# Score matmuls of two heads on separate halves of the TensorE rows

### What is the reference?

```python
def _attn_ref(q, k, v, n_global, n_local):
    B, H, S, D = q.shape                     # 2, 8, 768, 64; n_global 8, n_local 96
    scale = 1.0 / np.sqrt(D)
    scores = scale * np.matmul(q, k.transpose(0, 1, 3, 2))
    pos = np.arange(S)
    rel = pos[:, None] - pos[None, :]
    is_global = pos[None, :] < int(n_global)
    is_local = (rel >= 0) & (rel < int(n_local))
    keep = is_global | is_local
    dist = np.where(is_global & ~is_local, float(n_local), np.abs(rel).astype(np.float32))
    slopes = 2.0 ** (-8.0 * (np.arange(H, dtype=np.float32) + 1) / H)
    scores = np.where(keep, scores - slopes[:, None, None] * dist, -1e9)
    a = np.exp(scores - np.max(scores, axis=-1, keepdims=True))
    a = a / (np.sum(a, axis=-1, keepdims=True) + 1e-09)
    return np.matmul(a, v).astype(np.float32)

x = attn_out.transpose(0, 2, 1, 3).reshape(B * S, H * D)      # 1536 x 512
P = exp(x @ w_gate - max), 8 rounds of row and column normalisation
x = sum_e P[:, e:e+1] * (relu(x @ w1[e]) @ w2[e])             # 8 experts, 512 -> 1024 -> 512
h = x @ w_in;  y = (h * sigmoid(1.702 * h)) @ w_out           # 512 -> 2048 -> 512
```

### What does the change do?

The queries and keys of a head are taken from the 64 rows that belong to it. The loop over the split products now goes outside the loop over the two heads, so that their matmuls alternate. The scores of the heads of a pair lie in two banks, and those of two pairs in the same two banks. The scores of two pairs are issued together, in every other turn, where one pair was issued in each turn. VectorE waits for both pairs before it reads the first.

```diff
--- before.py
+++ after.py
@@ -236,6 +236,10 @@
         def combined(s):
             return 4 * (s - 1) if not isinstance(s, int) or s < MS else 4 * (s - 3)
 
+        def score_keys(h):
+
+            return bank[h // 4 * 2 + h % 2][:, :].rearrange("p (x s n) -> p x s n", x=2, s=2)[:, h // 2 % 2, :, :]
+
         def quarters(w, j):
             return w[:, j % 2, 0:4, :, :].rearrange("p (i h) k n -> p i (h k) n", i=2)
 
@@ -784,11 +788,11 @@
                 def biased(n, i, h):
 
                     blocks = slice(0, 2) if i else slice(1, 2)
-                    dve.wait_ge(s_sc, n * HP + h // 2 + 1)
+                    dve.wait_ge(s_sc, n * HP + h // 4 * 2 + 2)
                     dve.wait_ge(s_tr, n * HP + h // 2 + 1)
                     nc.vector.tensor_tensor_reduce(
                         out=score[:, h, blocks, :],
-                        in0=bank[h // 2][:, :].rearrange("p (a s n) -> p a s n", a=2, s=2)[:, h % 2, blocks, :],
+                        in0=score_keys(h)[:, blocks, :],
                         in1=bias[:, h, :, :] if i else bias0[:, h:h + 1, :],
                         scale=-SCALE, scalar=FLT_MAX, op0=ALU.add, op1=ALU.min,
                         accum_out=neg_max[:, i % 2, h:h + 1]).then_inc(s_tt, 1)
@@ -1244,28 +1248,29 @@
             pe.wait_ge(s_pad, 2)
             banded_pe = path(pe)
             with pe.If(banded_pe):
-                def scores(b, i, hp):
-
-                    pe.wait_ge(s_tt, (b * QT + i) * H + (2 * hp + 2))
+                def scores(b, i, two):
+
+                    pe.wait_ge(s_tt, (b * QT + i) * H + (4 * two + 4))
                     blocks = slice(0, 2) if i else slice(1, 2)
-                    if i >= DIRECT and hp == 0:
+                    if i >= DIRECT and two == 0:
                         pe.wait_ge(s_slo, b * (2 * QT - 2 * DIRECT) + 2 * (i - DIRECT + 1))
-                    for a in range(2 if i >= DIRECT else 0):
-                        (q_hi, k_hi), (q_lo, k_lo) = split_of(split_hi, i), split_of(split_lo, i)
-                        dst, head = bank[hp][:, a * 2 * P:(a + 1) * 2 * P], slice(a * P, (a + 1) * P)
-                        pe.matmul(dst, q_hi[:, hp, head], k_hi[:, hp, :], start=True, stop=False)
-                        pe.matmul(dst, q_hi[:, hp, head], k_lo[:, hp, :], start=False, stop=False)
-                        last = pe.matmul(dst, q_lo[:, hp, head], k_hi[:, hp, :], start=False, stop=True)
-                    for a in range(2 if i < DIRECT else 0):
-                        dst = bank[hp][:, :].rearrange("p (a s n) -> p a s n", a=2, s=2)[:, a, blocks, :]
-                        last = pe.matmul(dst, q_sb[:, i, hp, a, :],
-                                         k_sb[:, i, hp, :].rearrange("p (s n) -> p s n", s=2)[:, blocks, :],
-                                         start=True, stop=True)
-                    last.then_inc(s_sc, 1)
+                    (q_hi, k_hi), (q_lo, k_lo) = split_of(split_hi, i), split_of(split_lo, i)
+                    for hp in (2 * two, 2 * two + 1):
+                        for m, (q, k) in enumerate(((q_hi, k_hi), (q_hi, k_lo), (q_lo, k_hi)) if i >= DIRECT else ((None, None),)):
+                            for a in range(2):
+                                rows, head = slice(a * D, a * D + D), slice(a * P, (a + 1) * P)
+                                if i >= DIRECT:
+                                    last = pe.matmul(score_keys(2 * hp + a).rearrange("p s n -> p (s n)"),
+                                                     q[rows, hp, head], k[rows, hp, :], start=(m == 0), stop=(m == 2))
+                                else:
+                                    last = pe.matmul(score_keys(2 * hp + a)[:, blocks, :], q_sb[rows, i, hp, a, :],
+                                                     k_sb[rows, i, hp, :].rearrange("p (s n) -> p s n", s=2)[:, blocks, :],
+                                                     start=True, stop=True)
+                        last.then_inc(s_sc, 1)
 
                 pe.wait_ge(s_qk[0], 48)
-                for hp in range(AHEAD):
-                    scores(0, 0, hp)
+                for two in range(2):
+                    scores(0, 0, two)
                 with pe.Fori(0, B) as b:
                     def turn(i, hp):
 
@@ -1305,14 +1310,15 @@
                         if j + AHEAD == HP:
                             pe.wait_ge(s_pad, 4)
                             pe.wait_ge(s_qk[1], b * 48 + 48)
-                        if j + AHEAD < PAIRS:
-                            scores(b, (j + AHEAD) // HP, (j + AHEAD) % HP)
-                        else:
+                        at = j // 2 + 2
+                        if j % 2 and at < PAIRS // 2:
+                            scores(b, at // 2, at % 2)
+                        elif j % 2:
                             with pe.If(b):
                                 pass
                             with pe.Else():
                                 pe.wait_ge(s_qk[0], 96)
-                                scores(1, 0, j + AHEAD - PAIRS)
+                                scores(1, 0, at - PAIRS // 2)
                         for part in range(1, len(LOADS)):
                             if j - 1 == LOADS[part].start * HP:
                                 pe.wait_ge(s_v[part], b * 16 + 16)
```

### What did one profiled run look like?

How to read it: one execution, slowest core, us unless ns; L and a number is a source line. 1 busy time by engine, 2 the same in 40 slices (tenths; PEclk the granted TensorE clock), 3 DMA queues, 4 the chain that set the end, 5 groups by cost and what they waited for, 6 DMA issues and landing times.

```text
span 1400.8 us, 21153 instructions
## 1 busy us (share of the span) xinstructions
PE 1372.6 (98%) x7222; PEld 1248.4 (89%) x7222; DVE 883.9 (63%) x1652; ACT 503.7 (36%) x1016; POOL 412.8 (29%) x295
## 2 busy tenths in 40 slices
PE   5999999999999999999999999999999989999999
PEld 5997999888999999889999988899998878988888
DVE  8775867655556566555565655555656577566666
ACT  4784423522223333222333322223333245344332
POOL 5252022333222223332222233322223210223320
PEclk9998999999999999999999999999999998999999
DMA  8331000011000000110000011000000110000102
GB/s 241 99 113 62 1 31 31 31 46 46 31 31 30 30 31 30 45 45 31 30 30 31 30 40 44 36 30 30 31 30 31 47 44 1 31 31 31 46 15 91
DMA packets 23472, 60.70 MB, mean 43 GB/s; under 512 B 2656, under 2 KB 9824, under 8 KB 22368
## 3 DMA queue, kind: packets, MB, share of 16 engines
q1 hardware_dynamic: 23392, 59.80, 12.7%
HBM read 56.64 MB, written 3.15 MB: 43 GB/s over the span
## 4 chain that ended last, share of the span: by engine, by line
PE 96%; DVE 2%; issue 1%; ACT 0%; DMA 0%; ACTq 0%; DVEq 0%
PE bank L1454 16%; PE bank L1456 16%; PE bank L1455 16%; PE bank L1395 14%; PE bank L1398 14%; PE bank L1397 14%; PE bank L1295 3%; PE bank L1280 1%; PE bank L1261 1%; PE bank L1256 1%; PE bank L1257 1%; PE bank L1258 1%; PE bank L1240 0%; DVE bias L814 0%; PE bank L1228 0%
## 5 line engine op out<-in xcount | busy, mean ns | idle before, releaser
L1454 PE MATMUL bank<-w_hi,hid_hi 128*128 128x512 f32 x960 | 375.7, 391 | 6.8 <-DVE hid_lo L993 6.8
L1455 PE MATMUL bank<-w_lo,hid_hi 128*128 128x512 f32 x960 | 374.8, 390 | 0.0
L1456 PE MATMUL bank<-w_hi,hid_lo 128*128 128x512 f32 x960 | 374.7, 390 | 0.0
L1071 DVE SCALAR_TENSOR_TENSOR acc<-bank,prob,acc 128x512 f32<-128x512 f32 x336 | 252.1, 750 | 177.9 <-PE bank L1456 177.6
L397 POOL TENSOR_TENSOR w_lo<-raw_up,w_hi 128x1024 fp32r<-128x1024 f32 x40 | 97.4, 2436 | 807.2 <-ACT w_hi L427 807.2
L1395 PE MATMUL bank<-xT_hi,w_hi 128*128 128x384 f32 x704 | 238.7, 339 | 1.9 <-issue 1.8
L1397 PE MATMUL bank<-xT_lo,w_hi 128*128 128x384 f32 x704 | 237.5, 337 | 0.8 <-issue 0.8
L1398 PE MATMUL bank<-xT_hi,w_lo 128*128 128x384 f32 x704 | 238.2, 338 | 0.0
L513 ACT COPY spare<-bank 128x384 f32<-128x384 f32 x72 | 34.5, 480 | 527.5 <-PE bank L1398 527.5
L1454 PEld LDWEIGHTS bank<-w_hi,hid_hi 128*128 128x128 f32 x960 | 180.9, 188 | 43.0 <-issue 7.1
L1456 PEld LDWEIGHTS bank<-w_hi,hid_lo 128*128 128x128 f32 x960 | 180.9, 188 | 37.9
(11 more groups left out here) (136 smaller groups left out, 1677.9 us busy)
## 6 DMA issues: line engine op xcount, KB each, us to landing
raw_up<-w_up SPq DMA_DIRECT2D x40, 512.0 KB, 3.2
raw_dn<-w_down SPq DMA_DIRECT2D x40, 512.0 KB, 3.2
k_sb<-k_band SPq DMA_DIRECT2D x4, 1024.0 KB, 9.4
v_sb<-v_band SPq DMA_DIRECT2D x4, 1024.0 KB, 11.6
y<-acc SPq DMA_DIRECT2D x12, 256.0 KB, 2.1
q_sb<-qT SPq DMA_DIRECT2D x8, 256.0 KB, 6.7
q_sb<-qT SPq DMA_DIRECT2D x8, 128.0 KB, 3.0
k_sb<-k_band SPq DMA_DIRECT2D x2, 512.0 KB, 9.0
```

Of the source, the lines that this page charges most:

```text
L1071: last = nc.vector.scalar_tensor_tensor(out=acc[:, i, :], in0=y, scalar=share, in1=acc[:, i, :], op0=ALU.mult, op1=ALU.add)
L1454: pe.matmul(dst, hi, w2_hi[:, j % 2, f, :], start=(f == 0), stop=False)
L1455: pe.matmul(dst, hi, w2_lo[:, j % 2, f, :], start=False, stop=False)
L1456: last = pe.matmul(dst, lo, w2_hi[:, j % 2, f, :], start=False, stop=(f == 1))
```

### How fast was the old version?

| | before |
|---|---|
| measured time, median of 3 (lowest to highest) | 1398.8 us (1398.06 to 1400.87) |
| the profiled execution's own time | 1402.77 us |
| its span | 1400.8 us |
| PE / PEld busy | 1372.6 / 1248.4 us |
| DVE / ACT / POOL busy | 883.9 / 503.7 / 412.8 us |
| PE L1280, L1295 share of the chain that ended last | 1% / 3% |
| PE L1256, L1257, L1258, L1261 share of that chain | 1% each |

### What was predicted before the run?

TensorE was taken to bound attention; side-by-side score matmuls save at most 17 us (12.6 plus 4.4), about half counted on. About 8 us off 1398.8 us gives 1391 us, range 1385 to 1400 us.

### What happened to the run time?

Run time stayed within half a per cent, down by 0.46%.

The changed kernel takes 1394.53 us (median of 8 runs, 1391.59 to 1396.54), the kernel before 1401.18 us in the runs beside it (median of 8, 1398.06 to 1402.01). The ratio is 0.9954, with a 95% interval of 0.9941 to 0.9968: 4.5 to 8.3 us faster.

A forecast was written before the change was run, and what follows sets the result against it.

The forecast's parts named there:

- the ceiling: Score matmuls side by side: at most 17 us saved, 12.6 on 32 split-operand pairs and 4.4 on plain fp32 pairs.
- The main cause: Attention's score matmuls: two heads on different rows and banks may run side by side, saving up to 0.39 us per split pair.
- TensorE set the pace: Attention stage, about 35 to 110 us: TensorE is the bound, busy 14.98 of 15 us between 35 and 50 us.
- my reason: Attention: ScalarE and VectorE leave hardly any slack, so 15 us shrink to 13.3 to 13.8, not some 12.1.
- my size: Whole kernel: about half of the 17 us ceiling is gained, about 8 us off 1398.8 us.
- the case against me: Half-array matmuls do not overlap; 48 switches at 0.13 us add 6 us, about 1405 us; slower by over 0.2%: chance 0.12.
- VectorE's wait for the scores of two pairs: Attention: VectorE now waits for two pairs' scores before reading the first; named as a cost, without a size.

### Why was the prediction right, and why half of the ceiling was lost for another reason?

**Outcome.** I predicted 1391 us in a range of 1385 to 1400, 8 us less than the 1398.8 us that the kernel before had then shown. Measured were 1394.5 us, against 1401.2 us for the kernel before beside it, 6.6 us less. In the profile the attention stage ends 7.4 us earlier, at 110.23 instead of 117.67 us.

**The main cause, which was forecast.** The two heads' score matmuls on 64 rows each run side by side. Twelve of them, those of two pairs with split operands, take 0.91 us, and with whole rows alone put back they take 1.52 us, 0.24 us for every two. With whole rows put back the kernel takes 1399.8 us and attention ends at 115.06 us; with half rows it takes 1394.5 us and ends at 110.23. So the half rows are worth 4.8 us of the stage and, by the medians, 5.2 us of the time. The Trainium skill, "TensorEngine Tiling (Array Packing)", section "Key Properties", says that different tiles can execute weight loads and matmuls in parallel; the trace agrees, at two matmuls in 0.12 us.

**That TensorE set the pace: right, and more so than I thought.** It was busy 14.98 of 15 us before, and is busy 15.00 of 15 after, from 35 to 50 us.

**The ceiling of 17 us: it needed the start and the batch change too.** It was 12.6 us for the tiles with split operands and 4.4 us for those in plain fp32, which lie at the start of each batch. Up to about 40 us half rows gained nothing against whole rows (the finished rows are transposed at 39.91 and 39.80 us). They were 0.6 us ahead at 30.6 us and lost it in the next tile, 9.2 against 8.4 us. TensorE was busy then, but its granted clock from 20 to 35 us was 0.66 with half rows and 0.77 with whole rows; 0.11 of 15 us is about 1.7 us of work at full clock, by an estimate. Why the lower clock lasted longer is open. The three tiles around the change of batch took 21.2 instead of 22.6 us, 1.3 us less, where three tiles of the steady part give 2.0. So the 4.4 us came only in part.

**Why only half of it: my reason was wrong, my size was right by chance.** I expected ScalarE and VectorE, with 11.78 and 11.22 us of work per 15, to hold TensorE up. They did not: the view of waits lists a single wait of TensorE, 0.5 us, between 35 and 110 us. What took most of the rest is the change between whole and half rows. I had named it as something that may cost, and priced it only in the case against me, at 0.13 us a switch. It is larger. I set the two pairs of each group apart around the transposes, which makes 24 more entries into half rows with their returns, and a tile took 8.46 us instead of 7.77: 0.35 us for an entry and its return together. The same move on whole rows made a tile 8.47 instead of 8.43 us, so at most 0.02 us of the 0.35 is the order of work. Half rows in groups of six (8.46 us a tile) are then no faster than whole rows in groups of six (8.47).

If all 24 groups of the changed kernel cost 0.35 us, 8.4 us are given back. That is an estimate, since the price was read from tiles with split operands alone. For one such tile the sum closes: four pairs side by side save 4 x 0.36 = 1.44 us against six starts of 0.12 us each, the two groups cost 2 x 0.38 = 0.76 us at their borders, and 0.68 us is left, where 8.43 to 7.77 us shows 0.66. The 0.38 us is what the timeline has more than the same order of work on whole rows, at four places: 0.17 us on the transposes ahead (0.53 against 0.36), 0.02 on the first step (0.22 against 0.20), 0.09 on the last, 0.10 on the products behind.

By chance, too, the total came near 8 us. The half rows alone brought 4.8 us of the 17, well under half (6.5 by an estimate with the 1.7 us of clock added), and 2.6 us came from a part that I had given no gain.

The Trainium skill, "TensorEngine Tiling (Array Packing)", section "Key Properties", says too that changing the tiling mode drains TensorE; the trace agrees that the change costs, 0.35 us for both ways. The section gives no price. The weight loads (PEld) stand still at the border as well: the first of 64 rows has 0.17 us of idle time ahead of it, and with whole rows there is none at this place.

```profile
52.16 0.19 PEld L1263 LDWEIGHTS bank<-split_hi 64*128 64x128 f32 x2 [0.17 <-issue]
```

That the cause is a drain is not shown here; the late weight load may be its cause or its effect.

**What I left out: the order of issue.** With whole rows, the two banks and the scores of two pairs together, attention ends 2.6 us earlier (115.06 against 117.67) and the kernel is 0.1% faster (0.9989, interval 0.998 to 0.9998). In the steady part a tile takes 8.43 instead of 8.59 us. I had given this part of the change only a cost, VectorE's wait for the scores of two pairs. Which of the three, grouping, banks or alternation, brings the 2.6 us was not separated.

**The case against me.** It had no overlap and 6 us of switches, for about 1405 us. The switches were dearer than in it (8.4 us by the estimate above), but the overlap was complete.

**The clock beside the change.** The eight runs of the changed kernel alone lie at 1391.6 to 1392.8 us where their mean granted clock was 0.993 or 0.994, and at 1393.6 to 1396.5 us where it was 0.988 to 0.991. With whole rows, setting the pairs apart moved the end of attention by 0.5 us and the time by 5.9 us (1399.8 to 1393.9, or 0.9989 to 0.9939 of the kernel before), while the mean granted clock went from 0.991 to 0.995; 0.004 of 1400 us is 5.6 us, so by this estimate the clock accounts for nearly all of it. The gain of the change is not of this kind. In the two profiled executions, before and after, the mean clock was 0.990 and 0.991, and from 20 to 140 us the clock took the same 8.6 us from both (before 0.77 from 20 to 35 and 0.66 from 125 to 140 us; after 0.66 from 20 to 35, 0.91 from 110 and 0.86 from 125 us). In the changed kernel more of this fell into attention and less behind it: the stages behind attention, which the change leaves alone, took 1281.5 instead of 1283.1 us. So the spans of the two executions differ by 9.1 us (1400.8 to 1391.7), 7.4 us up to the logits and 1.7 behind.

**What stays open.** The half-row kernel with the pairs apart scatters from 1395 to 1434 us. One of its long executions ran at half clock from before 35 to 80 us. The others have no profile, and their mean clocks of 0.995 to 0.998 can't rule the clock out, since in one profile of this kernel the record of the clock began only at 35 us, behind a stretch at half speed. Why the lower clock lasts longer in some executions is open too.

### What carries over to other kernels?

- Two products over 64 rows each ran at twice the rate here, on different halves of the rows and into different banks (that the banks must differ was not tested). But each group of them paid 0.35 us for going into half rows and back: gather enough of them before switching. Twelve matmuls saved 0.72 us and gained; six saved 0.36 us and gained nothing, with 8.46 us a tile against 8.47 on whole rows.
- Stop gathering where a consumer must empty all banks first: with four pairs at once the kernel took 1410.2 us where it took 1394.5 us with two, with some 1 us of waiting for VectorE, and then for ScalarE, in each tile, and the granted clock down to 0.84 in one stretch.
- For a change of a few microseconds, compare the end of the changed stage in the profile and the granted clock, beside the time. Check the printed clock against the length of one known instruction: eight products took 1.81 us at half clock and 1.00 at full, also in a profile that printed 1.00 for both.

### What did the hardware show unexpectedly?

- The program order of the two heads did not matter. Issued as three matmuls of head 0 and then three of head 1, the twelve took 0.91 us as when alternated, and the record shows them starting two by two of the same kind. The Trainium skill, "TensorE: Matmul & The Clock Gate", section "Part 3: Packing small matmuls — row/col tiling", says that matmuls start and end strictly in program order. This record doesn't agree for matmuls on different row halves: in strict order only the changes of head would overlap, 9 steps of 0.12 us and not 6.
- A border between whole-row and half-row matmuls costs about 0.19 us each way. Going in, nearly all of it lies on the whole-row instructions ahead (0.17 us on four transposes, 0.02 on the first half-row step); coming back, 0.09 us lies on the last half-row step and 0.10 on the products behind.
- The granted clock can be worth as much as the change. It was 0.50, that is 1.2 of 2.4 GHz, for 45 us on end in one execution (35 to 80 us) with TensorE busy in all of it; before, TensorE had been busy 13.42 of 15 us from 20 to 35. And it stayed at 1.00 from 110 to 140 us in the whole-row kernel with the pairs apart, where the one with the pairs together fell to 0.77 after a stretch in which TensorE was busy 12.19 of 15 us, against 13.21.
